# Attention, MLP and soft experts in one kernel: two more expert weight tiles in token columns already read, tail transposes between two scores, a turned copy moved ahead of splits

## The diff under test

- Four tiles of the second group, not two, have places that the first group does not use. The two new places are the columns 0 to 1023 of the tokens (tiles 0 to 7), which the gather's first piece is the last to read; a new semaphore `tokens_read` says when. The other twelve tiles each go into a place that is used two tiles sooner. The scratch of the experts (hidden, hidden_t, partial, slot_t) and the places of the output move to columns that don't collide.
- In step 1 of each attention unit the tail of the unit before is turned, and on VectorE copied, between the step's two scores and not behind both.
- The last turned hidden copy on VectorE stands ahead of two splits and not behind them.

```diff
-EARLY_TILES = 2
+EARLY_TILES = 4
...
         if u < UNITS:
             score(2 * p)
+        if p == 1 and u > 0:
+            turn(u - 1, TAIL_TILE)
+            turn_fifth(u - 1, TAIL_TILE)
+        if u < UNITS:
             if u == 0 and p < LATE_STEPS:
                 bias.late_wait(pe, p + 1)
             score(2 * p + 1)
...
-        if p == 1 and u > 0:
-            turn(u - 1, TAIL_TILE)
-            turn_fifth(u - 1, TAIL_TILE)
...
             negate(2 * p)
+        if p == 1 and u > 0:
+            take(u - 1, TAIL_TILE)
+            take_fifth(u - 1, TAIL_TILE)
+        if u < UNITS:
             negate(2 * p + 1)
...
-        if p == 1 and u > 0:
-            take(u - 1, TAIL_TILE)
-            take_fifth(u - 1, TAIL_TILE)
...
-        weights = {**weights, "early": (mk.early_tile, second_early)}
+        read_places = [mk.xx[:, :, 512 * k:512 * k + 512] for k in range(2)]
+        weights = {**weights, "early": (mk.early_tile, second_early, *read_places)}
+        unread = [mk.xx[:, k, 8 * P + 512 * i:8 * P + 512 * i + 512] for k in range(3) for i in range(2)]
...
-        slot_t = x2[:, 4, 0:d_tiles * SLOTS].rearrange("p (t s) -> p t s", s=SLOTS)
+        slot_t = unread[4][:, 0:d_tiles * SLOTS].rearrange("p (t s) -> p t s", s=SLOTS)
...
-        hidden, hidden_t = [x2[:, k, :] for k in (0, 1)], [x2[:, k, :] for k in (2, 3)]
-        partial = x2[:, 4, :]
+        hidden, hidden_t = unread[0:2], unread[2:4]
+        partial = unread[4]
...
+        tokens_read = sem("tokens_read")
...
-            return (10 + tiles * col + t) % (2 * tiles)
+            return (tiles + tiles * col + t) % (2 * tiles)
...
                         if freed is not None:
                             sp.wait_ge(weights_used, used_after(*freed))
+                        elif i >= 2:
+                            sp.wait_ge(tokens_read, 1)
                         load_expert_tile(sp, mk, weights, w1, w2, n // 4, n % 4, i)
...
+                    if k == 0:
+                        last.then_inc(tokens_read, 1)
                     if k == len(PIECES) - 1:
                         last.then_inc(gathered_in, 1)
...
                 take_hidden(2)
+                take_hidden(3)
                 c_low(2)
                 c_low(3)
-                take_hidden(3)
```

## The program it belongs to

```python
# attention: batch 4, heads 8, seq 576, head_dim 64
scores = q @ k^T / sqrt(D) + bias.transpose(2, 0, 1)[None]     # bias from a small MLP over log distances
attn = exp(scores - max); attn = attn / (attn.sum(-1) + 1e-09)
x = (attn @ v).transpose(0, 2, 1, 3).reshape(2304, 512)
# MLP: 512 -> 2048 -> 512
h = x @ w_in
x = (max(h, 0) + alpha * min(h, 0)) @ w_out
# experts: 8 experts, 4 slots each, hidden 1024
logits = x @ phi
d = exp(logits - logits.max(0)); d /= d.sum(0) + 1e-09
slot_input = (d.T @ x).reshape(8, 4, 512)
slot_out[e] = max(slot_input[e] @ w1[e], 0) @ w2[e]
c = exp(logits - logits.max(1)); c /= c.sum(1) + 1e-09
out = c @ slot_out.reshape(32, 512)
```

## Baseline

| what | before |
|---|---|
| median of 3 runs | 814.58 us (814.2 to 816.38) |
| the profiled execution | 814.53 us, span 812.8 us, mean granted TensorE clock 0.982 |
| busy: TensorE, VectorE, ScalarE, GpSimd | 773.9, 465.0, 315.4, 176.8 us |
| idle of TensorE before the attention transposes (L743) | 4.8 us, of which 4.5 us until the VectorE copies of L657 |
| stretch 740 to 760 us | TensorE busy 16.15 us, granted clock 1.00, DMA share 0.36, 118 GB/s |
| stretch 760 to 780 us | TensorE busy 18.26 us, granted clock 1.00, DMA share 1.05, 361 GB/s |
| stretch 780 to 795 us | TensorE busy 11.89 us, granted clock 0.74, DMA share 1.10, 349 GB/s |
| stretch 795 to 813 us | TensorE busy 11.55 us, granted clock 0.59, DMA share 0.76, 258 GB/s |

### One profiled run, no edit

The page is one execution under the profiler, slowest core; times in us unless marked ns, Lnnn a source line. Parts: engine busy times, 40 slices in busy tenths (PEclk is TensorE's granted clock), DMA queues, the critical chain, the costliest instruction groups (busy, mean ns, idle before and its releaser), DMA issues. The chain is left out here.

```text
span 812.8 us, 13708 instructions
## 1 busy us (share of the span) xinstructions
PE 773.9 (95%) x5264; PEld 628.1 (77%) x5264; DVE 465.0 (57%) x957; ACT 315.4 (39%) x654; POOL 176.8 (22%) x112
## 2 busy tenths in 40 slices
PE   6889999999999999999999999999999999998976
PEld 3337878787877777889999999899999999985334
DVE  7997767767676776776533534444454353345133
ACT  7976565656664765433211211211121121123122
POOL 6675445534553350010100100100010000000000
PEclk9999999999999999999999999999999999999985
DMA  6899544236225301520100100010000007783998
GB/s 190 257 322 328 217 165 150 78 136 225 77 106 183 121 25 53 186 49 1 39 1 1 31 11 0 1 40 1 1 0 1 1 1 258 257 297 122 335 349 273
DMA packets 52480, 99.26 MB, mean 122 GB/s; under 512 B 6208, under 2 KB 22336, under 8 KB 50368
## 3 DMA queue, kind: packets, MB, share of 16 engines
q1 hardware_dynamic: 52416, 98.39, 36.5%
HBM read 82.97 MB, written 15.41 MB: 121 GB/s over the span
## 5 line engine op out<-in xcount | busy, mean ns | idle before, releaser
L1023 ACT ACTIVATE g_hi<-g 128x384 fp32r<-128x384 f32 x96 | 50.4, 525 | 303.3 <-DVE g L988 303.3
L984 DVE TENSOR_SCALAR neg<-h,alpha 128x384 f32<-128x384 f32 x96 | 59.3, 617 | 181.6 <-PE h L949 181.4
L855 ACT ACTIVATE prob<-prob,nmax 128x576 f32<-128x576 f32 x128 | 98.7, 771 | 92.7 <-DVE nmax L805 92.6
L949 PE MATMUL h<-x_hi,w_in_hi 128*128 128x384 f32 x384 | 129.7, 338 | 0.0
L805 DVE CUSTOM_DVE_ANT_0 prob<-scores,bias 128x576 f32<-128x576 f32 x128 | 91.6, 752 | 66.7 <-PE scores L731 53.0
L949 PE MATMUL h<-x_hi,w_in_lo 128*128 128x384 f32 x384 | 129.1, 336 | 0.0
L949 PE MATMUL h<-x_lo,w_in_hi 128*128 128x384 f32 x384 | 129.0, 336 | 0.0
L964 PE MATMUL y<-w_out_hi,g_hi 128*128 128x512 f32 x288 | 112.6, 391 | 0.0
L964 PE MATMUL y<-w_out_lo,g_hi 128*128 128x512 f32 x288 | 112.1, 389 | 0.0
L964 PE MATMUL y<-w_out_hi,g_lo 128*128 128x512 f32 x288 | 112.1, 389 | 0.0
L731 PE MATMUL scores<-k_hi,q_st 128*128 128x288 f32 x336 | 96.5, 311 | 2.3 <-DVE nmax L805 2.3
(11 more groups left out here) (157 smaller groups left out, 1246.5 us busy)
## 6 DMA issues: line engine op xcount, KB each, us to landing
expert_weights<-moe_w_dram SPq DMA_DIRECT2D x22, 1024.0 KB, 7.7
qk_raw<-qk_dram SPq DMA_DIRECT2D x16, 1184.0 KB, 5.9
expert_weights<-moe_w_dram SPq DMA_DIRECT2D x16, 512.0 KB, 9.0
bias_rows<-out_sb SPq DMA_DIRECT2D x24, 288.0 KB, 4.1
v<-v_dram SPq DMA_DIRECT2D x16, 320.0 KB, 3.0
bias<-bias_rows SPq DMA_DIRECT2D x16, 288.0 KB, 3.2
x_raw<-inverses SPq DMA_DIRECT2D x12, 384.0 KB, 5.0
out_dram<-xx SPq DMA_DIRECT2D x18, 256.0 KB, 3.2
```

What stands on the lines that cost most here:

```text
L855: act.activation(self.prob_of(s), self.prob_of(s), ACT.Exp, bias=self.nmax[:, k:k + 1], scale=-1.0, accum_out=keep.total[:, u % 2, col:col ...
L949: last = pe.matmul(self.h[n % 3][:, 0:MLP_CHUNK], weights.in_tile(part, f, kt), x[:, kt, :], start=kt == 0 and x is keep.x_hi and part is ...
L984: dve.tensor_scalar(self.neg[n % 2][:], bank, 0.0, keep.alpha[:, f:f + 1], ALU.min, ALU.mult).then_inc(self.neg_made, 1)
L1023: act.activation(self.g_hi[n % 3][:], self.g[n % 2][:], ACT.Copy).then_inc(self.g_hi_made, 1)
```

## A guess before measuring

The prediction took TensorE to carry the chain in attention and expert tail, so only removed stops pay. From 814.6 us it took 3.3 for the tail and 1.0 for attention, giving 810.3 us, range 806.5 to 814.0.

## On the chip

New time over old: 0.9897, so faster.

The kernel after takes 805.38 us (median; 804.54 to 806.82), the kernel before 814.39 us in the same comparison (814.11 to 816.38). The ratio is 0.9897, 95% interval 0.9869 to 0.9926: about 8.4 us by the ratio, 9.0 us by the medians. Timed again (6 executions, beside 17 of the kernel before at 812.11 us), the same kernel gave 806.65 us and a ratio of 0.9938 (0.9916 to 0.9961), which is 5.0 us.

What follows compares the result with a forecast made beforehand.

Steps and rivals of the forecast that it cites:

- The idle stretch of the transfers: Expert tail: sending two 1 MB tiles then moves the later stream about 6 us ahead, removing two weight stops: 1.9 us.
- The hidden copy: Expert tail: TensorE's 1.74 us stop for the last turned hidden copy shrinks by about 0.9 us.
- Attention: Attention units: removing 0.61 us waits in every second unit gains about 4.5 us; new stops return 3 to 4; net about 1.
- the term on new stops: Before the tail's transposes in attention: a new stop of 0.2 to 0.3 us in each of 15 units costs 3 to 4 us.
- The strongest counter-case: Attention: VectorE holds the second negation behind the reciprocal, delaying exponents; 0.6 us per unit costs 9 us, giving 816 to 818 us.
- The clock: End of the expert tail: a denser run up to it may keep TensorE's clock up somewhat longer, put at 0.5 us.

Runs made afterwards that it cites:

- the attention part alone: Kernel before plus only tail transposes and VectorE's tail copies between the two scores of step 1: 810.2 us beside 812.62 us, ratio 0.9971.
- the tail part alone: Kernel after with step 1 of the attention units as before, keeping the early tiles and earlier hidden copy: 807.87 us beside 812.62 us, ratio 0.9940.

## Afterwards

### Why the prediction was wrong

The change is faster mainly because TensorE's stops went. Attention is 1.9 us shorter (261.40 to 259.47 us from the first to the last weighing), and the expert part up to the first output product is 3.1 us shorter (63.50 to 60.38 us), of which 2.83 us are stops: 1.74 + 0.40 + 1.47 us before, 0.78 us after. Together that is 5.0 us. Nearly all that the timed 9.0 us hold beyond it is the granted clock of TensorE, which the prediction gave 0.5 us. That term is the step that failed.

- **The idle stretch of the transfers: right.** The prediction said that two tiles sent behind the gather's first piece move a stream bound by its bandwidth ahead, and that the two stops for weights go. They went, and the last of these weights were issued 6.1 us sooner (58.9 us behind the last MLP product and not 65.0). With all places as in the new kernel, but these two tiles sent as late as before, the stops came back (1.45 and 1.48 us), and the time to the first output product was 63.45 us, as before the change. The send time is the cause. That the other twelve tiles find a free place two tiles sooner was worth nothing by itself.
- **The hidden copy: right in size, but not a gain of its own.** It was forecast at 0.9 us. The stop fell by 0.96 us, from 1.74 to 0.78. But with the weights sent late, the earlier copy gained 0.05 us (63.45 against 63.50 us), as TensorE only waited longer for weights. With the weights sent early and the copy put back, the 0.96 us were lost again. So the two parts give 3.1 us together, and the copy part gives its share only behind the other.
- **Attention: the mechanism right, the term on new stops too large.** Forecast: 4.5 us gained, 3 to 4 us given back, net 1.0. Measured: 1.9 us net. With VectorE's order changed alone, attention was 4.50 us shorter, just the forecast gain; the tail transposes between the scores give 2.6 us back. The stops they brought are there (2.4 us in eight units and 1.6 us in seven, 4.0 in all), but the second kind costs little. With VectorE's order alone the eight transposes behind the tail take 1.24 us in the eight units and 1.34 us in the seven; in the units read, the weights of the second four are loaded 0.22 and 0.32 us late. With the second score between the tail and them they take 1.04 us. So in the eight units a stop of 0.30 us makes the half unit around it 0.27 us longer, but in four of the seven a stop of 0.19 us costs 0.01 us, and in three a stop of 0.29 us costs 0.10 us. The gap stood in no idle time of a matmul, only in the weight loads, and the prediction counted it on neither side. Against the kernel before, the change costs 0.17 us in a unit where there was no 0.6 us stop (16.16 to 16.33 us from one unit's last weighing to the next) and gains 0.48 us where there was one (16.70 to 16.22 us). Two of the working's figures were off without moving the sum: the tail's transposes want the bank 0.54 us earlier (they began at 158.04, the second score at 157.50) and not 0.65, and fifteen stops of 0.2 to 0.3 us are 3.0 to 4.5 us.
- **The strongest counter-case did not come.** It was that VectorE, holding the second negation behind the reciprocal, would delay the exponents. It does hold it (in one unit the negation starts at 158.56, where the score was made by 157.1), and ScalarE waits 1.16 us there, but no matmul waits for that exponent: TensorE does the weighing in the meantime (from 158.04, 2.4 us), and its waits for negations of scores are as long as before (1.7 us in three stops between 70 and 334 us, in both kernels). By its own terms this case would have given 814.6 + 4.5 - 3.3 = 815.8 us, the low end of the 816 to 818 us that were named.
- **The clock: the step that put the time out of the range.** The profiled executions differ by 9.4 us, of which the prediction's 0.5 us for the clock had to cover some 4. Beside the 1.93 us of attention, the 0.28 us of the MLP and the 3.12 us ahead of the output products, 2.31 us lie behind the first output product, where the work is the same and the mean granted clock was 0.57 before and 0.68 after, and 1.73 us lie ahead of the first weighing, where not an instruction differs. In that start the kernel before has two stretches with a lowered clock and the kernel after has one. The windows view of the kernel before for 30 to 40 and 40 to 50 us (stretch, length, busy time of TensorE, weight loads, VectorE, ScalarE and GpSimd, granted clock, DMA share, GB/s):

```profile
30.00:40.00 10.00, 7.72 (x92) 3.41 (x88) 9.79 (x13) 8.40 (x13) 6.78 (x7) 0.83 0.94 297
40.00:50.00 10.00, 7.30 (x96) 3.38 (x90) 9.88 (x12) 7.68 (x12) 7.35 (x7) 0.83 1.00 345
```

The same rows of the kernel after:

```profile
30.00:40.00 10.00, 7.66 (x112) 3.30 (x104) 10.00 (x14) 9.54 (x15) 7.95 (x8) 1.00 0.92 273
40.00:50.00 10.00, 7.63 (x96) 3.54 (x92) 9.73 (x13) 7.46 (x12) 6.78 (x8) 0.83 1.00 362
```

How much of this is the change's? Every execution has a span and a mean granted clock. With only two levels, full and half (the same 32 products take 1.93 or 3.64 us), its half-clock time is 2 x (1 - clock) x span: 29.3 us in the profiled execution before (0.982) and 17.7 us in that after (0.989). Over 117 executions of the nine kernels run here, in twelve sets with one constant for each set, the span grows by 0.30 us for each us at half clock, and 0.7 us of scatter are left. Taken back to full clock by that slope, the kernel before is at 803.4 to 803.9 us (three sets) and the kernel after at 798.3 and 798.6 us (two sets). The difference is 5.3 us, which agrees with the three stretches between the start and the first output product, 1.93 + 0.28 + 3.12 us. (The 0.28 us of the MLP, where the work is the same, are no more than its scatter: 392.62 to 393.06 us over all kernels.) By the same slope the attention part alone is 2.3 us below the kernel before, VectorE's order alone 5.0, the tail part alone 2.6, and the kernel after with the hidden copy put back 0.9 us above the kernel after, each with some 0.5 us of uncertainty.

The rest is half-clock time. It averages 23.9 us before (51 executions, standard error 0.7) and 19.1 us after (10 executions, 1.6). That is 4.7 us less, or 1.4 us of time at 0.30, with about 0.5 us of uncertainty. So the change is worth about 5.3 us whatever the clock does, and probably one or two more, and the 9.0 us of the first comparison were in part a favourable draw: the kernel before took 814.39 us there and 812.11 to 813.08 us in three later sets. Timed again, the same kernel gave 0.9938, 5.0 us, and with that ratio it would have been inside the forecast range. The forecast had 3.8 us for what is here 5.3, mostly because attention gave 1.9 us and not 1.0; that alone would not have left the range, for 5.3 and 0.5 us make 808.8 us. What did was the clock: 0.5 us forecast against some 4 us in the profiled pair, of which the averages leave 1.4 us to the change. The range was too narrow below because it left no room for what the clock does from one execution to the next.

What sets the half-clock time stays open. The theory was that stops of TensorE ahead of the output products lengthen it behind them. With one stop of 3.69 us put in at the place of the hidden copy, the tail grew by 2.9 us, no more than the stop itself, and the half-clock time averaged 19.9 us (standard error 1.5). With two stops of 1.74 and 1.41 us at the places of the weights it averaged 22.1 us (1.8). Both lie within two standard errors of the 19.1 us of after, and the second lies nearer to the 23.9 us of before. Kernels whose weights came early and that had no stop put in averaged 15.3 to 19.9 us in their sets, those with late weights 22.1 to 26.0, but for one set of the kernel before with 21.8. (All these figures hold the start's part too.) So the half-clock time was lower with early weights; through which of their effects is not shown.

The Trainium skill, page "TensorE: Matmul & The Clock Gate", section "Terms", puts the penalty of throttled time at that time times (1 - K/N), which is 0.5 us for each us at half clock. The runs here give 0.30. Here the measurement decides. An estimate by the page's factor would make the 4.7 us worth 2.4 us and not 1.4. The same page, section "What's actually happening", says that the number of slow matmuls at a kernel's start varies between runs of one kernel. The traces agree that the start varies, though here the granted clock is 1.00 for the first 30 us and falls only between 30 and 50 us: over the profiled executions the start, the same instructions in each, took 68.4 to 68.8 us in four of them, where only the stretch from 40 to 50 us has a lowered clock (0.83), and 69.8 to 70.8 us in six, where that from 30 to 40 us has it too.

### What to carry to other kernels

When an in-order engine copies out for TensorE, the cheapest cure of a stop is often the copy's own place in that engine's order; test it apart from moving the transposes, which here gave back 2.6 of 4.5 us. (By these figures the kernel after with its tail transposes put back behind both scores would be about 2.6 us faster still; that is an estimate, no run had it.) Where weights stream through reused places, look for the last reader of anything large just ahead of the stream: its start time counted, and not how soon the places were freed, and an earlier copy in front of a late transfer gained nothing until the transfer was early. Before a difference of 1% is given to a change, cut both traces at instructions that the change does not touch, and take the time at half clock out.

### What the runs showed of the hardware

- The granted clock of one unchanged kernel on one core isn't the same from one execution to the next. Within one set of 17 executions of the kernel before, the mean granted clock lay between 0.981 and 0.994. Over all 51 the half-clock time was 24 us on average, and each us of it cost 0.30 us of span, not 0.5. A likely reason, not shown by a run of its own, is that for part of this time TensorE waits anyway: behind the first output product it was busy for 18.31 of 24.52 us.
- A stop that the profile shows before a matmul can cost less than its length, when weight loads near it have gaps that no matmul row shows and that close as it comes: 4.0 us of new stops cost 2.6 us. In the units read, a stop of 0.30 us beside a gap of 0.22 us cost 0.29 us, and a stop of 0.19 us beside a gap of 0.32 us cost 0.02 us.
